# Expert stage: turning h by a DMA transpose instead of on TensorE, with the expert weights' work re-spread

**Profile.** The page is one execution under the profiler, slowest core; times in us unless marked ns, Lnnn a source line. Parts: engine busy times, 40 slices in busy tenths (PEclk is TensorE's granted clock), DMA queues, the critical chain, the costliest instruction groups (busy, mean ns, idle before and its releaser), DMA issues. The chain is left out here.

```text
span 1595.2 us, 26865 instructions
## 1 busy us (share of the span) xinstructions
PE 1462.8 (92%) x8305; PEld 786.8 (49%) x8306; DVE 815.0 (51%) x1427; ACT 583.2 (37%) x867; POOL 229.0 (14%) x328
## 2 busy tenths in 40 slices
PE   5887975599989899999959999999999999999998
PEld 4776764344444454555424444444444444444443
DVE  4888897776777766333333342525243434343323
ACT  2554543255444445343323232323232232323222
POOL 5755722011111122111100000000000000000000
PEclk9988887899999999999979999999999999999999
DMA  9585742444233331111110010101000000000000
GB/s 293 117 252 171 236 149 107 146 149 150 86 144 137 135 116 40 53 40 47 47 66 27 1 54 0 53 0 39 14 26 26 26 26 26 26 26 0 25 2 27
DMA packets 55561, 123.90 MB, mean 78 GB/s; under 512 B 4432, under 2 KB 20816, under 8 KB 53200
## 3 DMA queue, kind: packets, MB, share of 16 engines
q1 hardware_dynamic: 45904, 91.55, 17.4%
q0 software_dynamic: 9600, 31.63, 5.7%
HBM read 91.35 MB, written 31.81 MB: 77 GB/s over the span
## 5 line engine op out<-in xcount | busy, mean ns | idle before, releaser
L1585 PE MATMUL ps_o<-wo,act 128*128 128x512 f16 x1728 | 396.5, 379 | 0.9 <-DVE act L1718 0.9
L1572 PE MATMUL ps_hf<-yT,wi 128*128 (+1 forms) x1728 | 396.7, 379 | 0.0
L1713 DVE SCALAR_TENSOR_TENSOR act_f<-ps_hf,unit,sig 128x512 f32<-128x512 f32 x144 | 108.1, 750 | 376.7 <-ACT sig L1636 376.1
L1585 PEld LDWEIGHTS ps_o<-wo,act 128*128 128x128 f16 x1728 | 168.9, 98 | 205.3 <-DVE act L1718 1.9
L1572 PEld LDWEIGHTS ps_hf<-yT,wi 128*128 128x128 f16 x1728 | 167.9, 98 | 194.6 <-issue 0.3
L1294 PE MATMUL ps_he<-w,xT_e 128*128 x960 | 225.8, 394 | 25.8 <-ACT xT_e L1369 15.4
L1636 ACT ACTIVATE sig<-ps_hf,h_scale 128x512 f32<-128x512 f32 x144 | 99.0, 688 | 384.5 <-PE ps_hf L1572 384.5
L1323 PE MATMUL ps_ye<-w,hT_e 128*128 x960 | 213.7, 379 | 1.3 <-ACT hT_e L1341 1.3
L1294 PEld LDWEIGHTS ps_he<-w,xT_e 128*128 128x128 f16 x960 | 95.7, 101 | 150.7 <-issue 49.4
L1718 DVE TENSOR_TENSOR act<-act_f,act 128x512 f16<-128x512 f32 x144 | 99.7, 692 | 106.8 <-ACT act L1647 106.8
L1323 PEld LDWEIGHTS ps_ye<-w,hT_e 128*128 128x128 f16 x960 | 92.2, 98 | 105.6 <-issue 1.8
(11 more groups left out here) (218 smaller groups left out, 1293.8 us busy)
## 6 DMA issues: line engine op xcount, KB each, us to landing
raw<-in_moe_w SPq DMA_DIRECT2D x16, 2048.0 KB, 8.3
x_sb<-x_sorted POOLq DMA_DIRECT2D x44, 258.0 KB, 3.0
raw<-in_k SPq DMA_DIRECT2D x12, 768.0 KB, 9.5
raw<-in_v SPq DMA_DIRECT2D x12, 768.0 KB, 11.7
y_in<-y_rows SPq DMA_DIRECT2D x9, 1024.0 KB, 4.8
out<-o_sb SPq DMA_DIRECT2D x9, 1024.0 KB, 3.8
w<-in_q SPq DMA_DIRECT2D x8, 640.0 KB, 8.8
w<-in_q SPq DMA_DIRECT2D x8, 512.0 KB, 9.8
```

The lines of the kernel that those rows point to most:

```text
L1572: mm = m.matmul(ps_h[:, f % 2, :], t.wi16[:, wh, c, f * P:(f + 1) * P], yT[:, par, (2 * c + yh) * GROUP:(2 * c + yh + 1) * GROUP] if isins ...
L1585: mm = m.matmul(ps_o[:, j, :], act16[ah][f % 2][:, j * P:(j + 1) * P], t.wo16[:, wh, f, :], start=(f == 0 and ah + wh == 0), stop=(f == FC ...
L1713: v.scalar_tensor_tensor(act_f[f % 2][:], ps_h[:, f % 2, :], unit[:, b:b + 1], sig[f % 2][:], ALU.mult, ALU.mult).then_inc(act_done, 1)
```

**Starting point.**

| | before |
|---|---|
| time, median of 3 runs | 1590.05 us (1589.84 to 1593.26) |
| the profiled execution | 1596.96 us, span 1595.2 us |
| mean granted TensorE clock | 0.964 |
| PE / DVE / ACT / POOL busy over the span | 92% / 51% / 37% / 14% |
| turning of h on PE (first to last start) | 305.3 to 793.0 us |

**Task.**

```python
for e in range(E):                        # 8 experts, D = 512, F = 1024
    mask = e_idx == e
    h = np.maximum(x[mask] @ w1[e], 0.0)
    ye = h @ w2[e]
    out[mask] = gate_w[mask, None] * eom[mask, e, None] * ye
```

**Modification.**

- PE's 16 transposes of h per tile go, with their PSUM buffer and ACT's copy of it. In their place ACT issues, at the start of the next step, one transposing DMA (512 KB, SBUF to SBUF) from h16 into one of two hT buffers; PE's y matmuls wait for its landing. The layout of hT is now all high blocks, then all low blocks.
- h16 stays a single buffer: ACT writes the next tile's high half only when the DMA of the tile before has landed.
- The ReLU writes back into PSUM in place (no h_sb); the high and low halves are made from PSUM, and the h matmuls of tile m wait until the low half of tile m-2 is done.
- y has two PSUM banks instead of one.
- DVE's largest-value reduction of an expert's w1 moves to the end of the step before that of w2, and DVE's x scales and low halves of h and x come ahead of the weight work in the step. ACT's high halves of w1 come last in its step.

```diff
-def largest_by_partition(t, dve, v, j):
+def largest_by_partition(t, dve, v, j, k):
 
     wait(dve, t.wtop_done, j)
-    for k in range(2):
-        dve.wait_ge(t.raw_in[k], 16 * (j + 1))
-        v.tensor_reduce(t.wmax[:, k:k + 1], t.raw[:, k, :], AX.X, ALU.max,
-                        apply_absolute_value=True).then_inc(t.wmax_done, 1)
+    dve.wait_ge(t.raw_in[k], 16 * (j + 1))
+    v.tensor_reduce(t.wmax[:, k:k + 1], t.raw[:, k, :], AX.X, ALU.max,
+                    apply_absolute_value=True).then_inc(t.wmax_done, 1)
...
-    h_sb = sb("h_sb", [P, F])
-    hT = sb("hT_e", [P, FC * 2 * P], F16)
+    hT = [sb(f"hT_e{u}", [P, 2 * FC * P], F16) for u in range(2)]
-    ps_t = psum("ps_te", [P, FC * 2 * P], F16)
-    ps_y = psum("ps_ye", [P, 512])
+    ps_y = psum("ps_ye", [P, 2, 512])
...
 # PE
-                wait(pe, h_ready, 2 * (m - 1))
+                wait(pe, hlow_done, m - 1)
...
-            if alive(m, u, past, -1):
-                n = m - 1
-                pe.wait_ge(hlow_done, n + 1)
-                wait(pe, hT_ready, n)
-                for c in range(FC):
-                    for h in range(2):
-                        to = (2 * c + h) * P
-                        mm = m_.transpose(ps_t[:, to:to + P], h16[:, h, c * P:(c + 1) * P], t.ident16[:])
-                mm.then_inc(hT_ps, 1)
...
-                pe.wait_ge(hT_ready, n + 1)
-                wait(pe, y_ready, n)
+                pe.wait_ge(hT_in[u], 16 * i)
+                wait(pe, y_ready, n - 1)
...
 # ACT
-            if alive(m, u, past, -2):
-                n = m - 2
-                act.wait_ge(hT_ps, n + 1)
-                wait(act, y_ps, n + 1)
-                a.copy(hT[:].bitcast(F32), ps_t[:].bitcast(F32)).then_inc(hT_ready, 1)
+            if alive(m, u, past, -1):
+                n = m - 1
+                act.wait_ge(hlow_done, n + 1)
+                wait(act, y_ps, n)
+                act.sem_inc(passed, 1)
+                act.dma_start(hT[1 - u][:].rearrange("p (c s) -> p c s", s=P), h16[:].rearrange("p a f -> p (a f)"),
+                              transpose=True).then_inc(hT_in[1 - u], 16)
...
+            if past is None and alive(m, u, past, 0):
+                for half in range(2):
+                    act.wait_ge(h_ps, 2 * m + half + 1)
+                    a.activation(ps_h[:, u, half, :], ps_h[:, u, half, :], ACT.Relu, scale=DOWN).then_inc(h_ready, 1)
...
+            if past is None and alive(m, u, past, 0):
+                act.wait_ge(h_ready, 2 * m + 2)
+                wait(act, hT_in[1 - u], 16 * (i + u))
+                act.sem_inc(passed, 1)
+                a.copy(h16[:, 0, :], ps_h[:, u, :, :].rearrange("p a f -> p (a f)")).then_inc(hhigh_done, 1)
...
 # DVE: order within the step is now y; x scales; low halves of w2; largest of w2;
 # low halves of h and x; scales and low halves of w1; and last:
+            if past is None and steps(m, 1):
+                j = dve.value_load(t.max_job[0:1, bass.ds(m + 1, 1)], min_val=0, max_val=E)
+                with dve.If(j < E):
+                    largest_by_partition(t, dve, v, j, 0)
+                dve.sem_inc(passed, 1)
```

More of the change, by code:

```diff
@@ L1151, in experts @@
     x16 = sb("x16", [P, 2, DM], F16)
-    xT = [sb(f"xT_e{u}", [P, KC * 2 * P], F16) for u in range(2)]
-    h_sb = sb("h_sb", [P, F])
+    xT = [sb(f"xT_e{u}", [P, 2 * KC * P], F16) for u in range(2)]
     h16 = sb("h16", [P, 2, F], F16)
-    hT = sb("hT_e", [P, FC * 2 * P], F16)
+    hT = [sb(f"hT_e{u}", [P, 2 * FC * P], F16) for u in range(2)]
     y_sb = sb("y_sb", [P, DM])
@@ L1173, in experts @@
     hlow_done = sem("e_hlow_done")
-    hT_ps = sem("e_hT_ps")
-    hT_ready = sem("e_hT_ready")
+    hT_in = [sem(f"e_hT_in{u}") for u in range(2)]
     y_ps = sem("e_y_ps")
@@ L1318, in step @@
                 pe.wait_ge(t.wsplit_done, need2 + 1)
-                pe.wait_ge(hT_ready, n + 1)
-                wait(pe, y_ready, n)
+                pe.wait_ge(hT_in[u], 16 * i)
+                wait(pe, y_ready, n - 1)
                 for c in range(FC):
                     for wh, hh in ((0, 0), (0, 1), (1, 0)):
-                        mm = m_.matmul(ps_y[:, :], hT[:, (2 * c + hh) * P:(2 * c + hh + 1) * P],
+                        mm = m_.matmul(ps_y[:, u, :], hT[u][:, (hh * FC + c) * P:(hh * FC + c + 1) * P],
                                        t.w2_16[:, bass.ds(at2 + (wh * W_LEN + c * DM), 512)],
@@ L1348, in step @@
                 act.sem_inc(passed, 1)
+            if past is None and alive(m, u, past, 0):
+                for half in range(2):
+                    act.wait_ge(h_ps, 2 * m + half + 1)
+                    a.activation(ps_h[:, u, half, :], ps_h[:, u, half, :], ACT.Relu, scale=DOWN).then_inc(h_ready, 1)
+            if past is None and alive(m, u, past, 1):
+                act.wait_ge(xT_ps, m + 2)
+                wait(act, h_ps, 2 * m)
+                a.copy(xT[1 - u][:].bitcast(F32), ps_x[:].bitcast(F32)).then_inc(xT_ready, 1)
+            if past is None and alive(m, u, past, 0):
[3 more added lines that the diff above has]
+                a.copy(h16[:, 0, :], ps_h[:, u, :, :].rearrange("p a f -> p (a f)")).then_inc(hhigh_done, 1)
+            if past is None and alive(m, u, past, 2):
+                n = m + 2
+                act.wait_ge(xscale_done, n + 1)
+                wait(act, xT_ps, n)
+                act.sem_inc(passed, 1)
+                a.copy(t.ids[:, bass.ds(n, 1)], x_sb[u][:, DM:DM + 1])
+                a.activation(x16[:, 0, :], x_sb[u][:, 0:DM], ACT.Copy, scale=xscale[:, 0:1]).then_inc(xhigh_done, 1)
             if past is None and steps(m):
@@ L1357, in step @@
                 act.sem_inc(passed, 1)
[L1358 to L1380, removed]
         rounds(act, step)
@@ L1394, in step @@
                 wait(dve, y_out, 16 * n)
-                v.tensor_scalar(y_sb[:], ps_y[:], t.factor[:, bass.ds(n, 1)], t.w_unit[:, bass.ds(e, 1)],
+                v.tensor_scalar(y_sb[:], ps_y[:, 1 - u, :], t.factor[:, bass.ds(n, 1)], t.w_unit[:, bass.ds(e, 1)],
                                 ALU.mult, ALU.mult).then_inc(y_ready, 1)
[L1397 to L1414, removed]
             if past is None and alive(m, u, past, 2):
@@ L1430, in step @@
                 dve.sem_inc(xscale_done, 1)
+            if past is None and steps(m, -1):
+                j = dve.value_load(t.split_job[0:1, bass.ds(m - 1, 1)], min_val=0, max_val=E)
+                with dve.If(j < E):
+                    to = dve.value_load(t.split_to[0:1, bass.ds(m - 1, 1)], min_val=0, max_val=(SLOTS - 1) * SLOT_LEN)
+                    low_halves(t, dve, v, j, to, 1)
+                dve.sem_inc(passed, 1)
+            if past is None and steps(m):
+                j = dve.value_load(t.max_job[0:1, bass.ds(m, 1)], min_val=0, max_val=E)
+                with dve.If(j < E):
+                    largest_by_partition(t, dve, v, j, 1)
+                dve.sem_inc(passed, 1)
             if past is None and alive(m, u, past, 0):
                 dve.wait_ge(hhigh_done, m + 1)
-                v.tensor_tensor(h16[:, 1, :], h_sb[:], h16[:, 0, :], ALU.subtract).then_inc(hlow_done, 1)
+                v.tensor_tensor(h16[:, 1, :], ps_h[:, u, :, :].rearrange("p a f -> p (a f)"), h16[:, 0, :],
+                                ALU.subtract).then_inc(hlow_done, 1)
             if past is None and alive(m, u, past, 2):
@@ L1439, in step @@
                 low_halves(t, dve, v, 0, 0, 1)
+            if past is None and steps(m):
+                j = dve.value_load(t.split_job[0:1, bass.ds(m, 1)], min_val=0, max_val=E)
+                with dve.If(j < E):
+                    to = dve.value_load(t.split_to[0:1, bass.ds(m, 1)], min_val=0, max_val=(SLOTS - 1) * SLOT_LEN)
+                    weight_scales(t, dve, v, j)
+                    low_halves(t, dve, v, j, to, 0)
+                dve.sem_inc(passed, 1)
+            if past is None and steps(m, 1):
+                j = dve.value_load(t.max_job[0:1, bass.ds(m + 1, 1)], min_val=0, max_val=E)
+                with dve.If(j < E):
+                    largest_by_partition(t, dve, v, j, 0)
+                dve.sem_inc(passed, 1)
         low_halves(t, dve, v, 0, 0, 0)
```

**Effect.** Run time went up by 0.53%.

| | before | after |
|---|---|---|
| median | 1591.37 us (11 runs) | 1599.12 us (11 runs) |
| ratio | | 1.0053, 95% interval 1.0039 to 1.0067 |
| span, granted clock of the profiled execution | 1595.2 us, 0.964 | 1596.2 us, 0.953 |

The kernel became 7.8 us slower where 1550 us was predicted. The spans differ less because the attention stage ended 6.6 us earlier in the profiled execution of after (first h matmul at 284.79 instead of 291.41 us). From there to the end it is 1311.4 us against 1303.8, 7.6 us more.

The account below looks back on a forecast made before the run. The prediction took PE to bound the expert stage, with the single h16 loop as the new limit. Savings of 36 + 12 - 5 = 43 us gave 1547 us, stated as 1550 us, between 1538 and 1640.

Parts of the forecast that it names:

- PE bounds the expert stage: Expert stage: PE has no gap in a plain step; dropping h's 16 transposes saves 0.90 us each, 36 us over 40 tiles.
- The new places of the weight work and the x chain: Weight-work steps: reductions in two steps and x chain first save 12 us, half of PE's idle time ahead of h.
- The loop through the single h16: Landing, high copy, low half, issue, landing: fits in 10.79 us if issue to landing takes at most about 8 us.
- Beside a weight load it may not fit: Transposing DMA beside a weight load: the loop may overrun its step, but two hT buffers hide one late landing; no size.
- 5 us once for the last tiles: End of the expert stage: last tiles wait for a DMA where a short copy stood; 5 us charged once.
- The strongest way to be slower: Transposing DMA slow in ACT's issue or transfer: at 12 us the loop takes 14.8 us, total about 1710 us; slower overall 0.35.

**Why the prediction was wrong.**

The main cause: turning h on PE was worth about 17 us, not the 36 that the prediction credited, the new order of the weight work brought nothing by itself where 12 were credited, and the 512 KB transposing DMA that replaced the turn cost about 25. With a transposing DMA of one block in place of sixteen, all waits and orders kept, the kernel took 1577.3 us, 17.3 less than before; with all sixteen it took 7.8 more. The difference, 25 us, is the DMA's size. It fell in the 24 steps (of 37 measured) that carry weight work, loading and splitting the experts' weights: 23.1 us, of which 10.5 were idle time of PE and 12.5 the same matmuls taking longer, at a mean granted clock of 0.92 instead of 0.96. The prediction had no term for either.

- **PE bounds the expert stage, so 0.90 us goes in each of 40 steps, 36 us.** This is the step that failed first. A plain step was read and taken for all. It held there: the 13 steps without weight work went from 152.5 to 140.8 us. In the 24 steps with weight work PE waits for ACT and DVE anyway. With 15 of 16 transposes left out and nothing in their place, the kernel became 16.8 us faster than the same kernel (h turned on PE, new order of the weight work) with all of them, and those 24 steps gave 5.8 us where 24 times 0.84 would be 20 (the plain steps of that kernel went from 11.70 to 10.86 us). Instead PE idled 9.2 us more in them (37.0 against 27.8), most of it waiting for DVE's output, and its matmuls ran at a mean granted clock of 0.96 instead of 0.98.
- **The new places of the weight work and the x chain save 12 us of PE's idle time.** The new order alone, h still turned on PE, ran at 0.9991 of before (0.9970 to 1.0013): nothing. The wait that it was meant to shorten, PE's for the copy of xT, did go (14.5 us before), but 14.1 us of waits for DVE to empty y's PSUM bank came in its place. Beside the DMA turn the same order is worth 34 us, since the old one with the DMA took 1634.9 us; the change needs it to stay near before.
- **The loop through the single h16 fits if the DMA lands within about 8 us.** The size was right, and the plain steps fit: 5.0 us median landing, 4.3 at best, no wait on PE. Two things were missed. The issue itself holds ACT, 1.3 to 7.8 us, and ACT's ReLU and copy of xT for the next tile stand behind it in program order. And in a weight step the low half that the issue waits for is itself late, since DVE has 4.6 us of split weights or a 4.4 us reduction ahead of it, so nothing hides the issue.
- **Beside a weight load it may not fit, but two hT buffers hide one late landing.** The buffers hide a late landing from PE's y matmuls (0.6 us of waiting), but not a held issue from what stands behind it on ACT. With the weight loads cut to 256 KB the kernel took 1585.3 us and the loss of 25 us shrank by 16, while the same cut with h turned on PE changed nothing (1.0003, 0.9987 to 1.0020); so about 16 of 25 us is transposing DMA and loads meeting, and about 9 the DMA's size even with short loads.
- **5 us once for the last tiles.** Not there: from the last tile's h to the end of the program it took 2.9 us less.
- **The strongest way to be slower, a DMA of 12 us in every step, 1710 us.** It named the right place, the issue on ACT, but not the right steps. The slow case was some of the weight steps, not all steps: issues of 4.8 to 7.8 us came five times, and landings reached 12.6 us. The measured time lies inside the range of 1538 to 1640 us, but at no case that the prediction had worked out.

On transposing DMAs the Trainium skill (Advanced Engine Details and Errata, X-Bar Transpose (TRN2)) says that they are as fast as regular ones. No run here has a plain DMA of this size from SBUF to SBUF; plain DMAs of 1024 KB landed in medians of 3.8 (SBUF to DRAM) and 4.9 us (DRAM to SBUF) in the profiled execution of after, the transposing ones of 512 KB in 5.0 and in 4.3 at best, so the trace does not bear it out. The Trainium skill (DMA: Bandwidth & Descriptors, Issuing engines are not separate DMA queues) says that DMAs of all engines run on the same 16 DMA engines and interleave, and that the sequencer's time to initiate one is usually small beside the DMA. The first part agrees with what cutting the weight loads to 256 KB did (longest landing 8.0 instead of 12.6 us); the second does not hold for these DMAs, where the median issue is 2.0 us beside a landing of 5.0 and the longest 7.8 beside 12.6.

What remains open: how the 25 us divide between the issue on ACT and the landing. With a DMA of one block the issue took 1.1 us, while ACT waited even longer for landings (26.8 us in all, 19.4 with sixteen blocks); PE's waits for the copy of xT, which stands behind the issue on ACT, fell from 10.4 to 0.7 us, and DVE's waits for weight loads from 6.5 to 2.2. That points at the issue, but no run kept a short issue with the whole transfer, so it is not shown. Three other places of the DMA or of what waits for it were tried. Two only shifted the waits: x ahead of h in both queues (PE's wait for x from 21.9 to 7.2 us, for the copy of xT from 10.4 to 20.9; 1602.4 us), and a third block for h16 with a later issue (1616.7 us). A later issue with the single h16 made ACT wait 175 us for landings (1640.6 us). The issue from another engine than ACT was not tried, nor was a kernel with two PSUM banks for y and no turn of h at all; the 17 us are what the two kernels named above show.

**What to carry to other kernels.**

Work taken off an engine is worth its time only in the steps that this engine ends: list the step lengths over the whole stage, not one plain step, and price the saving by those at the floor. A DMA that replaces on-chip work has three prices, not one: its landing, the time its issue holds the issuing engine, and both again while bulk loads are in flight; ask what stands behind the issue in program order, and measure with a DMA of a sixteenth of the size before rearranging the waits. Price a gap on PE with the slower matmuls behind it: here they were 12.5 of 23.1 us.

**What the hardware showed.**

- A transposing DMA of 512 KB from SBUF to SBUF landed in 4.3 us at best, 5.0 in the median, 12.6 at worst, in 83,200 packets for 40 of them (252 bytes on average: 20.98 MB by 83,200).
- Its issue held ACT's queue 1.33 us at least, 2.0 in the median and 7.8 at most. For one 128x128 block it was 1.11 us in the median and 1.18 at most. Of the five issues of 4.8 us or more, four came 1.2 to 1.3 us behind a 2 MB load's issue on SP (379.77 behind 378.53 us) and one 4.7 us behind (492.64 behind 487.93); but one issue 1.2 us behind such a load (576.53 behind 575.29) took only 1.5 us. With 256 KB loads the longest was 3.5 us. By what mechanism a load holds the issue, these runs do not tell.
- Beside a 2 MB load a transposing DMA of one 128x128 block (32 KB) landed some 8 us after its issue began (382.83 us; what waited for it started at 391.08), though the issue held ACT only 1.13 us.
- Six times in after, behind gaps of 2.3 to 9.4 us on PE, the 24 matmuls of h took 6.9 to 8.1 us instead of 5.34, so a gap cost up to 2.8 us beyond itself. From 440 to 480 us, with two such groups and the start of a third, the mean granted clock was 0.80; in the same stretch of before it was 0.91.
